# The 1e-9 of the softmax sum moved from VectorE into TensorE's product, and a flag's register load without bounds

## The diff under test

The probabilities' buffers get 64 more columns, of which the first holds 1 and the others 0, written once. The fifth transpose takes 128 columns of them instead of 64. The row of `v_aug` that meets the column of ones holds 1e-9 in the column of the sum, so TensorE's product gives the sum with 1e-9 in it, and `normalise` takes the reciprocal of it directly. Four small memsets are added (two on GpSimd, two on VectorE, each with a wait), and `ps_o` starts with ones. The flag's register load is given no bounds.

```diff
--- before.py
+++ after.py
@@ -110,10 +110,9 @@
         redo8 = sb("redo8", [P, ROUNDS, 8])
         edge = sb("edge", [P, 2, TILES])
         nmax = sb("nmax", [P, 2, TILES])
-        probs = sb("probs", [P, PROBS, S])
+        probs = sb("probs", [P, PROBS, TT * P])
         pT = sb("pT", [P, 2, TT * P])
         xT = sb("xT", [P, 2, TT * P])
-        den = sb("den", [P, 2, TT])
         rden = sb("rden", [P, 2, TT])
         x = sb("x", [P, TT, B * PITCH])
         ident = sb("ident", [P, P])
@@ -190,6 +189,7 @@
         consts_ready = sem("consts_ready")
         psum_clean = sem("psum_clean")
         pads_zero = sem("pads_zero")
+        probs_padded = sem("probs_padded")
         empty_ready = sem("empty_ready")
         drams_filled = sem("drams_filled")
         wg_loaded = sem("wg_loaded")
@@ -465,6 +465,9 @@
                                     pattern=[[-P, TT]], channel_multiplier=-1).then_inc(consts_ready, 1)
             nc.gpsimd.iota(lead_slots[:, :], pattern=[[1, P]], base=0, channel_multiplier=0,
                            allow_small_or_imprecise_dtypes=True).then_inc(consts_ready, 1)
+            nc.gpsimd.memset(probs[:, :, S:TT * P], 0.0).then_inc(probs_padded, 1)
+            pool.wait_ge(probs_padded, 1)
+            nc.gpsimd.memset(probs[:, :, S:S + 1], 1.0).then_inc(probs_padded, 1)
             nc.gpsimd.memset(empty[:, 0:DM + 1], 0.0).then_inc(empty_ready, 1)
             nc.gpsimd.memset(empty[:, DM + 1:ROW].bitcast(I32), FAR).then_inc(empty_ready, 1)
 
@@ -482,7 +485,7 @@
             def mask(n):
 
                 pool.wait_ge(excess_ready, n + 1)
-                nc.gpsimd.tensor_tensor(probs[:, n % PROBS, :], score_tile(n), probs[:, n % PROBS, :],
+                nc.gpsimd.tensor_tensor(probs[:, n % PROBS, 0:S], score_tile(n), probs[:, n % PROBS, 0:S],
                                         ALU.subtract).then_inc(masked_ready, 1)
 
             def scatter_tokens(b):
@@ -632,18 +635,18 @@
                 pe.wait_ge(nat_copied, 2 * naturals)
                 if n > 0:
                     pe.wait_ge(pT_copied, n)
+                else:
+                    pe.wait_ge(probs_padded, 2)
                 src = probs[:, n % PROBS, :]
                 for c in range(TT):
-                    keys = P if c < FULL else S - FULL * P
-                    last = nc.tensor.transpose(ps_t[0:keys, c * P:(c + 1) * P], src[:, c * P:c * P + keys],
-                                               ident[:, :])
+                    last = nc.tensor.transpose(ps_t[:, c * P:(c + 1) * P], src[:, c * P:(c + 1) * P], ident[:, :])
                 last.then_inc(pT_in_psum, 1)
 
             def weighted_values(n):
                 g, t = divmod(n, TILES)
                 pe.wait_ge(pT_copied, n + 1)
                 if n == 0:
-                    pe.wait_ge(pads_zero, 4)
+                    pe.wait_ge(pads_zero, 6)
                 if t == 0:
 
                     pe.wait_ge(v_loaded[g % 2], VLOADS * (g // 2 + 1))
@@ -946,13 +949,13 @@
                     act.wait_ge(edges_ready, 2 * (i + 1))
                 if n >= PROBS:
                     act.wait_ge(pT_in_psum, n - PROBS + 1)
-                nc.scalar.activation(probs[:, n % PROBS, :], score_tile(n), ACT.Relu,
+                nc.scalar.activation(probs[:, n % PROBS, 0:S], score_tile(n), ACT.Relu,
                                      bias=edge[:, g % 2, t:t + 1], scale=-BIG).then_inc(excess_ready, 1)
 
             def exponentials(n):
                 g, t = divmod(n, TILES)
                 act.wait_ge(masked_ready, n + 1)
-                nc.scalar.activation(probs[:, n % PROBS, :], probs[:, n % PROBS, :], ACT.Exp,
+                nc.scalar.activation(probs[:, n % PROBS, 0:S], probs[:, n % PROBS, 0:S], ACT.Exp,
                                      bias=nmax[:, g % 2, t:t + 1]).then_inc(exp_ready, 1)
 
             def late_exponentials(n):
@@ -963,7 +966,7 @@
                                          scale=-1.0).then_inc(late_nmax_ready, 1)
                     act.wait_ge(late_nmax_ready, (n - CUT) // 3 + 1)
                 act.wait_ge(pT_in_psum, n - PROBS + 1)
-                nc.scalar.activation(probs[:, n % PROBS, :], score_tile(n), ACT.Exp,
+                nc.scalar.activation(probs[:, n % PROBS, 0:S], score_tile(n), ACT.Exp,
                                      bias=nmax[:, g % 2, t:t + 1]).then_inc(late_exp_ready, 1)
 
             def copy_pT(n):
@@ -1151,8 +1154,8 @@
 
                 g, t = divmod(n, TILES)
                 dve.wait_ge(late_exp_ready, n + 1 - CUT)
-                nc.vector.scalar_tensor_tensor(out=probs[:, n % PROBS, :], in0=score_tile(n), scalar=thr[:, g % 2, t:t + 1],
-                                               in1=probs[:, n % PROBS, :], op0=ALU.is_ge, op1=ALU.mult).then_inc(late_cut_ready, 1)
+                nc.vector.scalar_tensor_tensor(out=probs[:, n % PROBS, 0:S], in0=score_tile(n), scalar=thr[:, g % 2, t:t + 1],
+                                               in1=probs[:, n % PROBS, 0:S], op0=ALU.is_ge, op1=ALU.mult).then_inc(late_cut_ready, 1)
 
             def count_bad(i):
 
@@ -1177,7 +1180,7 @@
 
                 g, tiles = tiles_of(i)
                 after(counted)
-                most = dve.value_load(worst[0:1, 0:1], min_val=0, max_val=TILES)
+                most = dve.value_load(worst[0:1, 0:1])
                 with dve.If(most > 0):
                     first = TILES * g % HELD
                     wrap = max(tiles.start, min(tiles.stop, HELD - first))
@@ -1205,10 +1208,8 @@
                 n = 2 * g + h
                 if n > 0:
                     dve.wait_ge(x_ready, n)
-                nc.vector.tensor_scalar(den[:, h, :], o_slots[h][:, :, D], 1e-9, None, ALU.add).then_inc(norm, 1)
-                dve.wait_ge(norm, 2 * n + 1)
-                nc.vector.reciprocal(rden[:, h, :], den[:, h, :]).then_inc(norm, 1)
-                dve.wait_ge(norm, 2 * n + 2)
+                nc.vector.reciprocal(rden[:, h, :], o_slots[h][:, :, D]).then_inc(norm, 1)
+                dve.wait_ge(norm, n + 1)
                 if h == 0 and 2 <= g < 2 + CH:
                     add_logits(g - 2)
                 nc.vector.tensor_tensor(x[:, :, col:col + D], o_slots[h][:, :, 0:D],
@@ -1318,7 +1319,7 @@
             nc.vector.memset(k_nat[TAIL:P, FULL], 0.0).then_inc(pads_zero, 1)
             nc.vector.memset(ps_t[:, :], 0.0).then_inc(psum_clean, 1)
             nc.vector.memset(r_hot[:, :, TT, :], 0.0)
-            nc.vector.memset(ps_o[:, :, :], 0.0).then_inc(psum_clean, 1)
+            nc.vector.memset(ps_o[:, :, :], 1.0).then_inc(psum_clean, 1)
             for n, widths in enumerate(WIDTHS[:-1]):
                 for e, width in enumerate(widths):
                     nc.vector.memset(limit[:, n, e:e + 1], float(E * width + E) + (BOOST / (e + 1) if e < 2 else 0.0)).then_inc(limits_ready, 1)
@@ -1338,6 +1339,8 @@
                     dve.wait_ge(consts_ready, 12)
                     for u in range(2):
                         nc.vector.memset(v_aug[TAIL:P, u, FULL], 0.0).then_inc(pads_zero, 1)
+                        dve.wait_ge(pads_zero, 2 * u + 3)
+                        nc.vector.memset(v_aug[TAIL:TAIL + 1, u, FULL, :, D:D + 1], 1e-9).then_inc(pads_zero, 1)
                 if m == GROUPS:
                     push_down_last()
                 if m > 0:
```

## The computation

```python
# q, k, v: (2, 8, 576, 64) f32
scores = scale * np.matmul(q, k.transpose(0, 1, 3, 2))
kth = np.partition(scores, -32, axis=-1)[..., -32:-31]
mask = scores >= kth
scores = np.where(mask, scores, -1e9)
attn = np.exp(scores - np.max(scores, axis=-1, keepdims=True))
attn = attn / (np.sum(attn, axis=-1, keepdims=True) + 1e-09)
x = np.matmul(attn, v)          # 1152 x 512 after the heads are put side by side
# then: each row goes to its argmax expert of 8 (capacity 288);
# out = gate * relu(x @ w1[e]) @ w2[e]
```

## The kernel as it stood

| | us |
|---|---|
| median of three runs | 459.94 (458.46 to 462.5) |
| the profiled execution, its own time | 458.95 |
| the profiled execution, span of the trace | 457.2 |
| TensorE busy | 403.0 (88%) |
| VectorE busy | 288.4 (63%) |
| ScalarE busy | 237.9 (52%) |
| GpSimd busy | 231.9 (51%) |

### Its profile

One profiled execution on the slowest core, in us unless ns is written; L12 is line 12 of the kernel. 1 busy time (PEld: TensorE's weight loads), 2 busy tenths in 40 slices (PEclk: granted clock), 3 DMA queues, 4 the chain that ended last, 5 costly groups with the idle time before them and its releaser, 6 DMA issues. The chain is left out here.

```text
span 457.2 us, 8667 instructions
## 1 busy us (share of the span) xinstructions
PE 403.0 (88%) x2753; PEld 342.2 (75%) x2753; DVE 288.4 (63%) x1405; ACT 237.9 (52%) x420; POOL 231.9 (51%) x223
## 2 busy tenths in 40 slices
PE   2986768989898898895998999999999999999993
PEld 1553335778686686784787899887999999999771
DVE  2599999999999999988999965502021212121210
ACT  2233358988887888877688893132212121221320
POOL 4045468889888798897799910532001011120310
PEclk9999998999999999999799999999999999999998
DMA  4220132023050240322100103979999585776500
GB/s 103 54 46 6 38 108 52 3 65 108 14 160 1 46 127 1 118 85 81 27 2 2 27 3 151 378 272 279 384 350 349 191 271 198 257 234 237 190 22 20
DMA packets 53633, 57.84 MB, mean 126 GB/s; under 512 B 34382, under 2 KB 34382, under 8 KB 53584
## 3 DMA queue, kind: packets, MB, share of 16 engines
q1 hardware_dynamic: 51408, 52.51, 36.2%
q0 software_dynamic: 2176, 4.73, 2.8%
HBM read 45.39 MB, written 13.92 MB: 130 GB/s over the span
## 5 line engine op out<-in xcount | busy, mean ns | idle before, releaser
L480 POOL TENSOR_TENSOR rest<-below,scores 128x576 f32<-128x576 f32 x69 | 96.1, 1410 | 46.7 <-DVE below L1138 46.7
L666 PE MATMUL ps_o<-v_aug,pT 128*128 128x128 f32 (+2 forms) x800 | 102.2, 277 | 0.0
L666 PEld LDWEIGHTS ps_o<-v_aug,pT 128*128 128x128 f32 (+1 forms) x800 | 95.4, 184 | 1.6 <-issue 1.6
L485 POOL TENSOR_TENSOR probs<-scores,probs 128x576 f32<-128x576 f32 x66 | 93.3, 1429 | 0.9 <-ACT probs L949 0.9
L1073 DVE MAX8 cand<-scores 128x8 f32<-128x96 f32 x432 | 72.5, 243 | 12.4 <-ACT scores L923 12.4
L1039 ACT ACTIVATE scores<-ps_s 128x288 f32<-128x288 f32 x64 | 26.0, 412 | 103.7 <-PE ps_s L866 101.4
L638 PE MATMUL ps_t<-ident,probs 128*128 128x128 f32 (+1 forms) x360 | 54.7, 284 | 19.8 <-ACT pT L973 13.8
L866 PE MATMUL ps_s<-scores 128*128 128x192 f32 (+3 forms) x448 | 66.5, 306 | 0.0
L923 ACT ACTIVATE scores<-ps_s 128x576 f32<-128x576 f32 x72 | 46.1, 647 | 37.2 <-PE ps_s L608 20.5
L866 PEld LDWEIGHTS ps_s<-scores 128*128 128x128 f32 x448 | 64.4, 191 | 1.0 <-issue 0.7
L638 PEld LDWEIGHTS ps_t<-ident,probs 128*128 128x128 f32 (+1 forms) x360 | 37.2, 137 | 34.9 <-issue 20.2
(11 more groups left out here) (138 smaller groups left out, 398.7 us busy)
## 6 DMA issues: line engine op xcount, KB each, us to landing
w_sb<-in_moe_w_dram SPq DMA_DIRECT2D x9, 2048.0 KB
scores<-in_moe_w_dram SPq DMA_DIRECT2D x7, 2048.0 KB, 8.5
dispatched<-empty SPq DMA_DIRECT2D x18, 257.0 KB, 3.7
scores<-dispatched SPq DMA_DIRECT2D x21, 192.8 KB
out_dram<-empty SPq DMA_DIRECT2D x9, 256.0 KB, 2.9
q_nat<-in_q_dram SPq DMA_DIRECT2D x16, 128.0 KB, 2.4
k_nat<-in_k_dram SPq DMA_DIRECT2D x16, 128.0 KB, 2.4
v_aug<-in_v_dram SPq DMA_DIRECT2D x16, 128.0 KB, 2.4
```

The source lines that it names most:

```text
L480: nc.gpsimd.tensor_tensor(rest[:, n % 3, :], below[:, n % 3, :], score_tile(n), ALU.mult).then_inc(rest_ready, 1)
L485: nc.gpsimd.tensor_tensor(probs[:, n % PROBS, :], score_tile(n), probs[:, n % PROBS, :], ALU.subtract).then_inc(masked_ready, 1)
L666: last = nc.tensor.matmul(dst, lhs, v_aug[:, g % 2, c, h, 0:width], start=(c == 0), stop=(c == TT - 1))
```

## Expected

VectorE was taken to set the pace to about 222 us, then GpSimd and TensorE in the drain, TensorE from 299 us. Savings of 1.8 + 0.2 + 0.6 - 0.3 - 0.4 = 1.9 us gave 458.0 us, range 455.6 to 460.4.

## On the chip

Change in run time: -1.0%.

| | before | after |
|---|---|---|
| median of four runs, us | 461.22 (458.46 to 463.2) | 455.35 (454.6 to 456.43) |
| profiled execution, its own time | 458.95 | 455.4 |
| span of its trace | 457.2 | 453.7 |
| VectorE busy | 288.4 | 285.5 |
| TensorE busy | 403.0 | 404.4 |

The ratio is 0.9898, 95% interval 0.9852 to 0.9944: faster by 1.0%, about 4.7 us by the ratio (the medians lie 5.9 us apart, the two profiled executions 3.55), where 0.4% (1.9 us) was forecast. Timed again on another chip, the ratio was 0.9909 (0.9877 to 0.9941).

The account below looks back on a forecast made before the run.

Parts of the forecast that it names:

- That VectorE paces the kernel up to 222 us and then no longer: Before the drain: VectorE busy nine tenths or more of each slice, GpSimd waiting for it, until about 222 us.
- Nine normalisations of 0.20 us before 222 us, 1.8 us, and 0.2 us for the last one: Softmax normalisations on VectorE: removing the addition saves 1.8 us before 222 us and 0.2 us between last product and router.
- Two memsets with waits, 0.3 us: Added on VectorE: estimated cost 0.15 us each, 0.3 us, from the 272 ns of the large memset.
- The bounds are a sixth of 0.95 us at four flags, 0.6 us: Flag's load on VectorE: dropping its checks saves 0.6 us, where nothing is queued behind load and branch, some four times.
- The wider transposes, at most 0.4 us: Fifth transpose on TensorE: weight load grows from 113 to 143 ns, costing 0.4 us at most over some 15 tiles.
- The way to the other side: Drain: earlier VectorE shifts the interleaving, TensorE pays the wider load and a lost slot per tile, ending at about 461.5 us.
- The end of the path: From 299 us to the end: the experts run at TensorE's pace; no separate size given.

## Review

### Why the kernel got faster, and by more than was predicted

The main cause: VectorE's search for each row's 32nd largest score sets the kernel's pace up to about 220 us, and the change takes two small things out of it: an addition of 0.20 us in each normalisation, and the two bounds instructions (0.206 us) behind the flag that VectorE loads into a register after each search. Moving the 1e-9 alone gave a ratio of 0.9947 (0.9914 to 0.998); dropping the bounds of the flag's register load alone gave 0.9971 (0.9943 to 0.9999); both together 0.9898 and, timed again, 0.9909. With both put back and the rest of the change kept, the ratio was 1.0006 (0.9976 to 1.0035). GpSimd's last wait for VectorE before the drain (the last twenty tiles) ended at 217.42 us instead of 222.03, 4.61 us earlier. In this pair of traces 3.5 us of it reached the end; over all runs the time fell by about 4.7 us by the ratio, 5.9 between the medians.

- *That VectorE paces the kernel up to 222 us and then no longer* was right for these two kernels. In the changed one GpSimd has no wait for VectorE from 217.42 to 258 us, and a new wait of 0.73 us on VectorE at 233 us left TensorE's 4.62 us whole. But the limit moves with VectorE's load. With the flag loaded twice the idle gaps behind ten flags grew by 6.95 us and the kernel took 6.8 us more; with a second addition in every normalisation VectorE spent 13.2 us more and the kernel took 12.3 us more (both times by the ratio). In both, GpSimd kept waiting for VectorE in the drain, at the end 2.68 us where the kernel before has 0.73.
- *Nine normalisations of 0.20 us before 222 us, 1.8 us, and 0.2 us for the last one* fit what was measured: the reciprocal now stands where the addition stood, and the sum alone gave 0.53% (2.4 us, with an interval of 0.9 to 3.9). From the router's first product to its next transposes TensorE took 1.16 us before and 0.97 after, the 0.2 us of the last normalisation.
- *Two memsets with waits, 0.3 us*: they take 0.06 us each, and with their waits lengthened VectorE's stretch there by 0.23 us (from 1.11 to 1.34).
- *The bounds are a sixth of 0.95 us at four flags, 0.6 us* is the term that was mis-sized. The two instructions (183 and 23 ns) stand at every flag, and most of their time shows. Of seven flags before 222 us the gap behind each became shorter, by 0.14 to 0.16 us where it had looked like nothing (0.07 to 0.10 us) and by up to 0.56 us where it was long, together from 2.56 to 0.43 us, 2.1 us. Not all of that is the bounds': between two kernels without the addition, one with and one without bounds, the same seven gaps differ by 1.6 us, and at the sixth flag the load itself took 0.90 us before and 0.60 after. The prediction took the 0.95 us there for a place with nothing queued behind the load, and a gap of 0.08 us for a sign that the load was hidden. In fact the same six MAX8 (1.04 us) stood in the queue at each of these flags. The chain of load, bounds and branch was just longer than them, so each of its instructions counted.
- *Nothing was foreseen on the DMA that gathers the flag.* VectorE waited 1.18 us for it at the sixth flag before and 0 after. In seven traces with bounds this wait was 0.68 to 1.80 us, in seven without at most 0.17. Moving the stores of zeros that follow it in the queue left it at 1.57 us, so they are not its cause; what is stays open. Counted from the second flag on, the sum closes: 1.8 us of the nine additions, 1.83 us of the gaps behind flags two to seven and 1.18 us of this wait make 4.81 us, and the stretch from the second flag to the end of GpSimd's last wait before the drain got 4.80 us shorter. Ahead of the second flag the changed kernel's trace was 0.19 us later, with a wait of 0.42 us for GpSimd that the trace before has not.
- *The wider transposes, at most 0.4 us* cost nothing: with padding, wide transposes and memsets alone the ratio was 1.0006, and two stretches of the drain, one of nine tiles and the one behind it, took TensorE 19.18 and 10.13 us against 19.19 and 10.14.
- *The way to the other side*, TensorE losing a slot per tile, did not occur, by the same numbers.
- *The end of the path* was thought of as TensorE's alone. In the changed kernel's trace the first expert began 6.06 us earlier and TensorE then waited 2.19 us for token rows, with the DMA engines full of weights. The wait differs from trace to trace (0.7 us in a second trace of the same kernel, none in one without padding), and loading those rows ahead of the second expert's second weight matrix, w2, only turned it into one of 1.3 us for w2 (454.99 us, no gain). So part of a gain can be lost there, and this order of the queue didn't win it back.

The predicted 458.0 us was reckoned from 459.94; the kernel before ran at 461.22 over four runs, the changed one at 455.35, just below the range of 455.6 to 460.4. The way and the mechanism were right; the sum was too small because the bounds were priced at 0.6 us where the gaps gave 1.6 to 2.1, because the gather's wait of 1.2 us was not in it, and because it took off up to 0.4 us for transposes that cost nothing.

The kernel that kept the savings and dropped the machinery did no worse: without addition and bounds, and with no padding or wide transposes, it took 453.87 us, ratio 0.9898 (0.9862 to 0.9934), where the changed kernel beside it had 0.9909. With the router's addition left out too (both sums are at least 1, so 1e-9 changes nothing in float32) and the stores of zeros earlier it took 453.2 us, ratio 0.9875 (0.9838 to 0.9911). The intervals overlap those of the change, so a lead is not shown; that the padding is not needed for the gain is.

### What to carry to other kernels

On the engine that sets the pace, read its sequencer's rows too: a register load behind queued work is hidden only as long as the load, what is checked on it and the branch are together shorter than that work. A gap of nearly nothing behind it (here 0.08 us, where instructions without a wait overlap by 0.07) says that the edge is passed, not that there is room. Bounds on such a load are instructions (0.2 us each time here) that no busy time counts. Before moving a tiny operation to another engine, ask whether it changes the value at all: here leaving the addition out gave the whole of its gain.

### What the runs showed of the hardware

- A VectorE tensor_scalar of 128x5 f32 took 141 to 165 ns reading PSUM and a median of 1155 ns (170 to 1258) reading and writing SBUF, while GpSimd ran tensor_tensor instructions of 1.41 us. Four of the long ones (0.43 to 1.26 us) that were compared with GpSimd's rows ended within 0.1 us of the end of GpSimd's instruction; the three that came when GpSimd had nothing left to run, from 282 us on, took 0.17 us each. The Trainium skill (SBUF — State Buffer, Who interferes with whom) says that a tensor_scalar in one of its two-port modes and GpSimd exclude each other for a whole instruction. The durations agree with it even for five columns, 0.17 us alone and up to 1.26 us beside GpSimd; that the mode is the cause was not tried by itself. A reciprocal of the same size, also reading and writing SBUF, took 190 ns.
- A second register load with its bounds cost 0.6 to 0.9 us of VectorE idle time each, more than its own rows sum to at the median (305 + 183 + 26 ns = 0.51 us).
- The register load itself took 302 to 316 ns at most flags and 0.55 us at the first, but 0.55 to 0.90 us at the sixth and seventh in the twelve traces with stores of zeros issued around them, and 0.31 us there in the two traces with these stores moved ahead. The longer load shows in the gap behind it: 0.95 and 0.64 us against 0.36 and 0.39. Why the stores lengthen it was not tried.
- A transpose whose weights are 128 keys wide costs TensorE no more time than one with 64, though its load is recorded with 143 instead of 113 ns.
